# The chunk states of a decaying linear attention as one scan, another order of its last two rounds, and shorter passages between its stages

**Profiler page.** One profiled execution on the slowest core, in us unless ns is written; L12 is line 12 of the kernel. 1 busy time (PEld: TensorE's weight loads), 2 busy tenths in 40 slices (PEclk: granted clock), 3 DMA queues, 4 the chain that ended last, 5 costly groups with the idle time before them and its releaser, 6 DMA issues. The chain is left out here.

```text
span 904.2 us, 16339 instructions
## 1 busy us (share of the span) xinstructions
PE 873.4 (97%) x5725; PEld 780.5 (86%) x5725; DVE 435.5 (48%) x828; ACT 321.8 (36%) x709; POOL 283.8 (31%) x279
## 2 busy tenths in 40 slices
PE   7999998889999999999999999999999999999994
PEld 5888887778898998998988999999999999999894
DVE  7889899662223223222224545445445445445442
ACT  4576665523222323222222233223223223223221
POOL 3235665355635674375617102001001001001001
PEclk9999999799999999999999999999999999999998
DMA  9977775668877878747617002002002002000000
GB/s 154 171 133 142 163 156 151 226 218 288 255 244 247 289 252 255 253 118 222 177 53 228 18 0 71 1 1 71 1 1 70 1 1 70 1 1 36 1 1 35
DMA packets 140975, 107.92 MB, mean 119 GB/s; under 512 B 103354, under 2 KB 129074, under 8 KB 140898
## 3 DMA queue, kind: packets, MB, share of 16 engines
q0 software_dynamic: 25696, 66.09, 23.0%
q1 hardware_dynamic: 115202, 40.79, 20.3%
HBM read 89.51 MB, written 17.35 MB: 118 GB/s over the span
## 5 line engine op out<-in xcount | busy, mean ns | idle before, releaser
L1427 POOL DMA_INDIRECT out<-of,idi x24 | 23.6, 983 | 370.1 <-DVE of L1513 305.4
L1247 PE MATMUL bank<-WX,hdTh 128*128 (+1 forms) x496 | 130.7, 345 | 3.0 <-DVE hdTl L1300 1.7
L1471 PE MATMUL bank<-xT_h,wi_h 128*128 128x512 f32 x288 | 114.2, 396 | 0.0
L1471 PE MATMUL bank<-xT_l,wi_h 128*128 128x512 f32 x288 | 113.6, 395 | 0.0
L1471 PE MATMUL bank<-xT_h,wi_l 128*128 128x512 f32 x288 | 113.4, 394 | 0.0
L1531 ACT ACTIVATE ee<-bank 128x512 f32<-128x512 f32 x96 | 57.3, 597 | 148.7 <-PE bank L1471 144.8
L1553 DVE TENSOR_SCALAR em<-ee 128x512 f32<-128x512 f32 x96 | 43.1, 449 | 136.6 <-ACT ee L1531 134.4
L1233 PE MATMUL bank<-WX,xdTh 128*128 (+1 forms) x372 | 99.6, 403 | 2.9 <-ACT xdTh L1273 1.4
L1534 ACT ACTIVATE g_h<-gg 128x512 fp32r<-128x512 f32 x96 | 60.6, 631 | 114.2 <-DVE gg L1558 112.5
L1171 POOL TENSOR_TENSOR WX<-raw_w,WX 128x3072 fp32r<-128x3072 f32 x14 | 95.7, 6834 | 15.4 <-DMA WX<-moe_w 11.4
L1562 DVE TENSOR_TENSOR g_l<-gg,g_h 128x512 fp32r<-128x512 f32 x96 | 69.4, 722 | 60.2 <-ACT g_h L1534 59.3
(11 more groups left out here) (215 smaller groups left out, 1444.1 us busy)
## 6 DMA issues: line engine op xcount, KB each, us to landing
WX<-moe_w POOLq DMA_DIRECT2D x14, 1536.0 KB, 10.0
raw_w<-moe_w POOLq DMA_DIRECT2D x14, 1536.0 KB, 8.1
xd<-sorted_x SPq DMA_DIRECT2D x31, 193.0 KB, 5.1
sorted_y<-yd SPq DMA_DIRECT2D x31, 192.5 KB, 4.3
xg<-sorted_y SPq DMA_DIRECT2D x6, 770.0 KB, 4.4
nat_a<-alpha SPq DMA_DIRECT2D x32, 144.0 KB, 3.4
nat_k<-k SPq DMA_DIRECT2D x32, 144.0 KB, 3.3
nat_q<-q SPq DMA_DIRECT2D x32, 144.0 KB, 4.4
```

What stands on the lines that cost most here:

```text
L1247: last = pe.matmul(y_out(t)[:, 0:DM], hdT[a][:, k * P:(k + 1) * P], WX[:, bass.ds(off + (b * WE + KD * F + k * DM), DM)], start=(k == 0 an ...
L1471: last = pe.matmul(bank[4 + i % 2][:, :], a[:, k, w], b[:, k, :], start=(k == 0 and m == 0), stop=(k == KD - 1 and m == 2))
```

**Timings so far.**

| What | Value |
|---|---|
| median of 3 runs | 904.02 us (901.72 to 905.69) |
| the profiled execution | 905.82 us, its span 904.2 us |
| TensorE busy over the span | 873.4 us (97%) |
| VectorE, ScalarE, GpSimd busy over the span | 435.5, 321.8, 283.8 us |
| 90 to 120 us (attention): TensorE, VectorE busy | 28.96, 27.09 us of 30 |
| 150 to 180 us (out of attention): TensorE busy, mean granted clock | 25.09 us of 30, 0.83 |
| 300 to 450 us (experts): TensorE busy | 150.00 us of 150 |
| 870 us to the end: TensorE busy | 22.89 us |

**Computes.**

```python
# q, k, v: (4, 8, 768, 48), alpha the same, between 0.8 and 1.0; float32
for t in range(S):
    state = alpha[:, :, t, :, None] * state + np.einsum('bhd,bhe->bhde', k[:, :, t], v[:, :, t])
    y[:, :, t] = np.einsum('bhd,bhde->bhe', q[:, :, t], state)
x = y.transpose(0, 2, 1, 3).reshape(3072, 384)

# eight experts, w1 (8, 384, 1024), w2 (8, 1024, 384)
logits = normed(x) @ normed(expert_emb).T / tau
expert_idx = np.argmax(logits, axis=1)
gate_w = softmax(logits)[np.arange(N), expert_idx]
for e in range(E):
    mask = expert_idx == e
    out[mask] = gate_w[mask, None] * (np.maximum(x[mask] @ w1[e], 0.0) @ w2[e])

# dense layer, w_in (384, 2048), w_out (2048, 384)
h = out @ w_in
g = np.where(h > 0.0, h, np.exp(np.minimum(h, 0.0)) - 1.0)
return g @ w_out
```

**Change tried.** The states: the five scaled products of a pair now lie in one tile, with the chunk as the innermost index, and VectorE makes all states with one scan over 240 elements in place of four operations; GpSimd writes the decays of the chunks to a tile `carry` of the same shape (`Gz`), with a zero where a new row begins. Both halves of `Ys` wait for the scan. The last two rounds have an order of their own on TensorE, VectorE and ScalarE: the scan before the second decay scan and `Qh` of the last round, the scores and `KV` of the last round with nothing between. The routing of the last batch but one goes to the scatters sooner, and three of them stand at the head of GpSimd's list. The first expert's upper weights are made by ScalarE (`V0`, `V1`) instead of VectorE (`W2`). The ladder of small table steps is split in two around tile 1's split; TensorE reads the position of a tile one tile ahead (`K`). In the last group of the dense layer the products of the last two parts are made in another order of tiles, and the copies of tiles 0 and 2 go to ScalarE, those of 1 and 3 to VectorE. The last waits for the output are SyncE's.

```diff
         gam = [at(f"gam{u}", [P, C], where=a_at) for u in range(2)]
+        carry = [at(f"carry{u}", [P, D, C - 1], where=a_at) for u in range(2)]
...
         causal = at("causal", [P, P], where=a_at)
-        st = [at(f"st{u}", [P, C, D], where=a_at) for u in range(2)]
-        std = [at(f"std{u}", [P, C, D], where=a_at) for u in range(2)]
+        st = [at(f"st{u}", [P, D, C - 1], where=a_at) for u in range(2)]
+        std = [at(f"std{u}", [P, D, C - 1], where=a_at) for u in range(2)]
...
         ROUND_VE = (("G", 1), ("Kh0", 1), ("Kh1", 1), ("M0", 0), ("R", 1), ("F", 1), ("LA", -1), ("Qh0", 1), ("Qh1", 1),
-                    ("S2", 0), ("S3", 0), ("S4", 0), ("S5", 0))
+                    ("S5", 0))
...
                     ("Yn1", -1), ("Ln1", -1), ("St1", 0), ("St2", 0), ("St3", 0), ("St4", 0), ("St5", 0), ("yT0", 0))
-        ROUND_PO = (("Gm", 1), ("M1", 0), ("Za", 2), ("Zm", 2))
+        ROUND_PO = (("Gm", 1), ("M1", 0), ("Gz", 1), ("Za", 2), ("Zm", 2))
...
         SOON = ({"S5": ("Rl", "Rx", "Dl")}, {"R": ("Rc", "Rb", "Ro"),
-                                             "S5": ("Rs", "Rn", "Rw", "Rd", "Y0", "Y1", "Y2", "Y3", "Y4", "Y5", "Y6", "Y7",
-                                                    "Rp", "Rr", "Ng", "Nk")}, {"Kh1": ("Ns", "Nt", "Nr"), "Qh1": ("Y8",)})
+                                             "S5": ("Rs", "Rn", "Rw", "Rp", "Rr", "Ng", "Nk", "Rd", "Y0", "Y1", "Y2", "Y3", "Y4",
+                                                    "Ns", "Nt", "Nr", "Y5", "Y6", "Y7")}, {"Qh1": ("Y8",)})
...
         PARTIAL = BATCHES - 1
-        X_STEPS, P_STEPS = 4, 9
+        X_STEPS, P_STEPS = 3, 9
...
                         ("Tq0", 1), ("Tq1", 1), ("Yi0", 0), ("Yi1", 0), ("Ys0", 0), ("Ys1", 0)]
+            if n == PAIRS - 2:
+                out_ = [(x, n) for x in ("KT0", "KT1")] + [("Tk1", n + 1), ("A0", n), ("A1", n), ("YN0", n - 1), ("YN1", n - 1),
+                                                           ("KV", n), ("Tq1", n + 1)]
+                out_ += [(x, n) for x in ("Yi0", "Yi1", "Ys0", "Ys1")] + [("Tq0", n + 1)]
+            if n == PAIRS - 1:
+                out_ = [(x, n) for x in ("KT0", "KT1", "A0", "A1", "KV")] + [("YN1", n - 1)]
+                out_ += [(x, n) for x in ("Yi0", "Yi1", "Ys0", "Ys1")] + [("YN0", n - 1)]
...
             out_ = with_route(ROUND_VE, ROUTE_VE, n)
-            sums = [(f"S{i}", n) for i in range(2, C)]
+            sums = [("S5", n)]
             if n == PAIRS - 1:
-                out_ = [("M0", n), ("M1", n), ("W2", 0)] + sums + [("W0", 0), ("LA", n - 1), ("W1", 0),
-                                                                   ("NM", PARTIAL), ("N0", PARTIAL), ("N1", PARTIAL)]
+                out_ = [("M0", n), ("M1", n)] + sums + [("W0", 0), ("W1", 0), ("LA", n - 1),
+                                                        ("NM", PARTIAL), ("N0", PARTIAL), ("N1", PARTIAL)]
+            if n == PAIRS - 2:
+                out_ = [("M0", n)] + [(x, n + 1) for x in ("G", "Kh0", "Kh1")] + [("LA", n - 1)] + sums
+                out_ += [(x, n + 1) for x in ("R", "F", "Qh0", "Qh1")] + [("Y8", PARTIAL - 1)]
...
             if n == PAIRS - 2:
-                behind("Ln1", ("SP", PARTIAL * C))
+                behind("Ln1", *[("SP", PARTIAL * C + j) for j in range(2)])
+                behind("St5", *[("SP", PARTIAL * C + j) for j in range(2, C - 1)])
             if n == PAIRS - 1:
-                behind("Kt1", *[("SP", PARTIAL * C + j) for j in range(1, 3)])
-                behind("St5", *[("SP", PARTIAL * C + j) for j in range(3, 5)])
+                out_ = [(x, n - 1) for x in ("yT1",)] + [("Kt0", n), ("Kt1", n), ("V0", 0)] + [(f"St{i}", n) for i in range(1, C)]
+                out_ += [("Yn1", n - 1), ("Ln1", n - 1), ("V1", 0), ("SP", TT - 1), ("yT0", n)]
             if n == PAIRS:
-                behind("yT1", ("SP", PARTIAL * C + 5), ("SM", PARTIAL))
+                behind("yT1", ("Yn0", n - 2), ("Ln0", n - 2), ("SM", PARTIAL))
...
                 elif b == PARTIAL - 1 and r == 1:
-                    out_ += roots + [(f"X{i}", b) for i in range(X_STEPS)]
+                    out_ += roots
                 elif b == PARTIAL - 1 and r == 2:
-                    out_ += [("SC", b * C + j) for j in range(C)]
+                    out_[0:0] = [("SC", b * C + j) for j in range(HC)]
+                    out_ += [("SC", b * C + j) for j in range(HC, C)] + [(f"X{i}", b) for i in range(X_STEPS)]
...
                     2, (f"H{last}",))
-        acE = Steps(sem("acE"), ["E0", "G0"] + [f"O{t}" for t in range(1, GT, 2)]
+        acE = Steps(sem("acE"), ["E0", "G0"] + [f"O{t}" for t in range(0, GT, 2)]
...
                     + ["X0", f"E{last}", "X1", "X2", f"G{last}"], 2)
-        veE = Steps(sem("veE"), ["M0", "G0"] + [f"O{t}" for t in range(0, GT, 2)] + ["L0"]
+        veE = Steps(sem("veE"), ["M0", "G0"] + [f"O{t}" for t in range(1, GT, 2)] + ["L0"]
...
                     pe.wait_ge(s_v[u], n // 2 * 32 + 32)
-                    acA.wait(pe, "Ln0", n - 1)
+                    if n < PAIRS - 1:
+                        acA.wait(pe, "Ln0", n - 1)
...
                 if kind == "Ys":
-                    acA.wait(pe, "St1", n)
-                    veA.wait(pe, "S5" if i else "S2", n)
+                    veA.wait(pe, "S5", n)
...
                             rows = slice(DP * h, DP * h + D)
-                            last = pe.matmul(y_bank(n, i)[rows, m * P:(m + 1) * P], std[u][rows, c, :],
+                            last = pe.matmul(y_bank(n, i)[rows, m * P:(m + 1) * P], std[u][rows, :, c - 1],
...
                         acA.wait(pe, "C1", n + 1)
+                    elif n == PAIRS - 2:
+                        veA.wait(pe, "M1", n + 1)
...
                     acA.wait(ve, f"St{i}", n)
-                    veA.wait(ve, f"S{i - 1}", n)
+                    poA.wait(ve, "Gz", n)
                     peA.wait(ve, "Ys1", n - 2)
-                    return ve.scalar_tensor_tensor(out=std[u][:, i, :], in0=std[u][:, i - 1, :], scalar=gam[u][:, i:i + 1],
-                                                   in1=st[u][:, i, :], op0=ALU.mult, op1=ALU.add)
+                    return ve.tensor_tensor_scan(flat(std[u]), flat(carry[u]), flat(st[u]), 0.0, ALU.mult, ALU.add)
...
                 if name[0] == "W":
-                    if name == "W2":
-                        ve.wait_ge(s_raw0[0], 16)
-                        return ve.tensor_copy(parts_of(0)[0][:, W12[0]], raw[0][:, :])
...
                     else:
-                        veA.wait(ve, "W2", 0)
+                        acA.wait(ve, f"V{i}", 0)
...
                 kind, i, u = name[:2], int(name[-1]) if name[-1].isdigit() else 0, n % 2
+                if kind[0] == "V":
+                    ac.wait_ge(s_raw0[0], 16)
+                    cols = slice(i * KD * F // 2, (i + 1) * KD * F // 2)
+                    return ac.activation(parts_of(0)[0][:, cols], raw[0][:, cols], ACT.Copy)
                 if kind == "SM":
-                    acA.wait(ac, "Yn1", PAIRS - 2)
+                    acA.wait(ac, "Yn0", PAIRS - 2)
...
                     poA.wait(ac, "Gm", n)
-                    peA.wait(ac, "Ys1", n - 2)
                     veA.wait(ac, "S5", n - 2)
-                    return ac.activation((st if i > 1 else std)[u][:, i, :], bank[5][:, (i - 1) * D:i * D], ACT.Copy,
+                    return ac.activation(st[u][:, :, i - 1], bank[5][:, (i - 1) * D:i * D], ACT.Copy,
...
                 return po.tensor_scalar(rows0[:, :], rows_i[:, :], spread[0][:, 0:1], None, ALU.add)
-            if i == 2:
-                return po.tensor_copy(first[:, :], rows0[:, 0:2])
...
                     return po.memset(al[u][:, starts], 0.0)
+                if name == "Gz":
+                    poA.wait(po, "Gm", n)
+                    veA.wait(po, "S5", n - 2)
+                    return po.tensor_copy(carry[u][:, :, 1:], gam[u][:, 2:].unsqueeze(1).to_broadcast([P, D, C - 2]))
                 veA.wait(po, "G", n)
-                veA.wait(po, "S5", n - 2)
+                poA.wait(po, "Gz", n - 2)
...
         def pe_d(pe):
+            places = {}
             def position(t):
-                return pe.value_load(kth[0:1, t:t + 1], min_val=0, max_val=E - 1) if t >= EARLY else 0
-            def half_of(k):
-                return pe.snap(k % 2 * (2 * WE)) if not isinstance(k, int) else k % 2 * (2 * WE)
+                if t not in places:
+                    k = pe.value_load(kth[0:1, t:t + 1], min_val=0, max_val=E - 1) if t >= EARLY else 0
+                    places[t] = (k, pe.snap(k % 2 * (2 * WE)) if t >= EARLY else 0)
+                    places.pop(t - 2, None)
+                return places[t]
...
                     i = int(name[2])
-                    k_ = position(t)
+                    k_, off = position(t)
...
                         acD.wait(pe, f"Re{i}", t - 1)
-                    off = half_of(k_)
...
                 for name, t in steps:
```

(53 more changed lines are left out.)

**Forecast.** TensorE was taken to bound the kernel almost everywhere, VectorE a close second in attention. Terms of -3.4, -1.5, -0.9, -0.5, -0.5 and +0.8 us summed to -6.0 us, or 898.0 us, range 893.5 to 902.5.

**Effect.** Change in run time: -0.23%.

The changed kernel takes 900.83 us (median of 20 runs, 898.90 to 903.44); the kernel before, run beside it, 902.94 us (20 runs, 900.68 to 906.08). The ratio is 0.9977, its 95% interval 0.9966 to 0.9988: 2.1 us less. The profiled execution has a span of 900.8 us.

A forecast was written before the change was run, and what follows sets the result against it.

The forecast's parts named there:

- The reordered last two rounds: Passage out of attention: states ahead of VectorE's second scan, last scores at about 158.2 us instead of 161.59, -3.4 us.
- -1.5 us for the clock: Passage out of attention: less TensorE time at the lower clock, -1.5 us and not more, as three scatters precede GpSimd's mask.
- The steady rounds: Fourteen attention rounds: no gain, within 1 us in all; +0.8 us for extra waits entered the sum.
- Splitting the ladder: Table ladder: splitting it takes about -0.9 us of the 1.73 us gap at 193 us.
- Reading the positions ahead: Gap at 198.53 us: earlier loading of positions takes -0.5 us of it.
- The sooner tile in the last group: Last group: tile 0 ends three matmuls sooner, and so does its chain of scatters, -0.5 us.
- The rival: Last attention round: casts waiting for weights hold everything behind 3 to 4 us; half-round products cost 0.3 us per round; slower: 0.07.

**Why the prediction was wrong: the passage gave nothing, and the gain came from a step that it didn't price.**

The forecast was 898.0 us, that is 6 us less than the 904.02 us at hand; measured were 2.1 us less, 900.83 us, inside the range that was given and a third of the change that was forecast. That it lies inside the range is owed to a gain of some 2.3 us that the forecast didn't have.

**The main cause of what was measured.** The change wins at the end of the kernel and between its stages, and spends most of it in attention. Moving the last waits for the output from GpSimd to SyncE is alone worth about 2.3 us: with them put back, and all else as changed, the kernel took 903.68 us, 1.0002 times the kernel before (0.9990 to 1.0013), against 0.9977 for the changed kernel. In the traces the stretch from the start of the last scatter to the end is 7.9 us in every kernel in which GpSimd waits and 6.0 us in every one in which SyncE does, so 1.9 us of the 2.3 are seen in place. The forecast named this move nowhere and gave it no time.

**The reordered last two rounds, forecast at -3.4 us and -1.5 us for the clock: about nothing.** This is the step that failed. It took TensorE's wait for the states, 1.95 us, as what set the passage out of attention, and put the last scores at 158.2 us; they ran at 163.81 us (161.59 before the change). The traces show three limits right behind that wait. First, the three scatters put at the head of GpSimd's list held its mask, and TensorE waited 1.94 us for the mask instead. The forecast saw that gap but charged it only against the clock, which was no better: 0.77 on average from 150 to 180 us, against 0.83 before. Second, the token rows: with those scatters behind the mask TensorE ran its last scores at 160.63 us instead of 163.81, then waited 3.11 us for the load of the first token rows, issued at 169.54 us, and the kernel took 901.35 us, no less. The rows wait for the scatters, which share the DMA engines with 3 MB of the first expert's weights. That the weights are what delays them is shown by loading the second half of them behind the rows: the rows' load went out at 166.64 us, 2.6 us sooner, and TensorE no longer waited for it. But then it waited 3.67 us for ScalarE, which had waited 5.01 us for those weights, and the kernel took 901.43 us. The Trainium skill, "DMA: Bandwidth & Descriptors", section "Issuing engines are not separate DMA queues", says that DMAs started by different engines run on the same 16 DMA engines and interleave; the trace agrees, since SyncE's weights held up GpSimd's scatters by those 2.6 us.

Third, ScalarE: its copy of the first hidden values stands behind a step of the last batch's routing, which waits for VectorE, and VectorE for GpSimd's roots of the token norms (1.87 and 1.74 us in the two kernels that follow). Where TensorE came to it early it waited there: 2.25 us with the positions read late, where the clock had stayed full up to that wait, and 2.12 us with the last waits put back on GpSimd. The products behind that copy start at 180.47 to 183.53 us in the six kernels that have the new order, and at 179.87 us in the kernel before with only the scan put in, which has the old order of these rounds, behind steady rounds of the same length, and a dip of the clock as well (0.78 from 158 to 162 us). So the new order brought nothing up to there. The rows of that kernel and, below, of the one with the positions read late:

```profile
179.87 0.47 PE L1237 MATMUL bank<-WX,xdTh 128*128 128x512 f32 x1 [0.32 <-ACT hd L1286]
```

```profile
180.50 2.28 PE L1255 MATMUL bank<-WX,xdTh 128*128 128x512 f32 x6 [2.25 <-ACT hd L1305]
```

The scatters weren't much sooner either. The first went out at 153.43 us against 153.71 before, since it waits for a late routing step of its batch, a reciprocal that now ended at 152.64 us (153.42 before), and the sixth went out later, at 163.54 us against 161.08, with the mask between them. The order of the experts, which starts the weights, came at 152.91 us instead of 149.24. With the scatters behind the mask, putting the old order of the routing back too started the weights 1.4 us sooner and left the rows' load at 169.5 us, so this order alone isn't the limit.

**The steady rounds, forecast at +0.8 us: +1.9 to +2.1 us.** The direction was right, the size was off. The forecast let the scan end near 146.7 us and all twenty state products at 147.8 us, as before; but twenty of them took 1.30 us in the kernel before, so by its own numbers they end at 148.0. Eight of them used to run while VectorE was still summing, so that only twelve (0.86 us) stood behind the last sum; now twenty (1.34 us) do, and the scan ends only 0.1 to 0.2 us sooner than the sums did, as it has to wait for all five copies. Eight of the fourteen rounds up to the 15th decay scan so grew by 0.3 to 0.5 us (one from 9.95 to 10.31 us), all fourteen together by 2.1 us (128.86 to 130.98 us). The scan put alone into the kernel before made it 905.01 us, 1.0023 times that kernel. With the four sums kept and only the early start of those eight products taken away the kernel took 909.88 us and that round 10.50 us, so the lost overlap is the cost and the scan a partial repayment. VectorE's 2.4 us of freed work in 30 us bought nothing, as TensorE was the bound engine; on that the forecast was right.

**The passages.** Splitting the ladder was forecast at -0.9 us: the gap fell by 0.7 us (1.73 to 1.02). Reading the positions ahead was forecast at -0.5 us at 198.5 us, where the gap didn't move (0.80 to 0.79 us, it was a wait for a copy of ScalarE). It paid at places that the forecast didn't name: 0.6 us at 205 us and 0.75 us near 472 us, and with the positions read late again the kernel took 902.03 us, 1.1 us more, which by itself isn't clear of the intervals. The sooner tile in the last group was forecast at -0.5 us: from the same products of the group before (at 825.43 us before the change, at 824.51 after it) to the first scatter of the last group it is 67.12 us before and 66.49 after, -0.6 us. Counted from the first scatter of the group before it is -0.8 us (63.98 to 63.18), as that scatter follows these products 0.17 us later in the changed kernel. The ladder and the last group weren't run by themselves; these are distances in the traces.

**The sum.** -2.3 (end wait), -1.1 (positions), -0.6 (last group), -0.7 (ladder) and +1.9 (scan) make -2.8 us; the measured -2.1 us leaves +0.7 us for the reordered rounds, or +0.3 us with the 1.9 us that the traces show for the end wait. That last figure is a remainder, of the size of the intervals, and the old order of these rounds wasn't run with the rest of the change.

**The rival, 906 us by way of ScalarE's casts in front of the state copies, did not come.** The first cast ended at 165.66 us, and the state copies began at 168.03, behind the products that they copy.

**What to carry to other kernels.**

An operation that does several small steps at once saves time on its engine and gives up the overlap inside the steps: before joining them, look for who starts on the first partial result, and whether the engine that is relieved is the one that bounds the stage. When a wait on the critical path is to be removed, list what becomes ready next and when (here a mask, then rows from DMA, then a copy behind another engine's routing): the gain is the distance to the second limit, not the length of the wait. And look at what lies behind the last instruction of the kernel; which engine holds the final wait may be worth more than a round of reordering.

**What the runs showed of the hardware.**

- A final wait for scattered output cost 1.9 us more on GpSimd than on SyncE: 7.9 against 6.0 us from the start of the last scatter to the end, in nine traces without an exception. What GpSimd does in these 1.9 us no row shows.
- The dip of TensorE's clock isn't the same each time the same steps run. Behind the same 1.94 us wait for the mask the granted clock was 0.50 until about 173 us in the changed kernel's profile, was 0.50 too but back at 1.00 by 164 us with the last waits put back on GpSimd, and was 1.00 throughout 150 to 180 us with the positions read late; up to that point the three kernels run the same steps. The first transposes of token rows were at 176.04, 171.85 and 172.14 us. The windows of the changed kernel and, below, of the kernel with late positions:

```profile
158.00:162.00 4.00, 3.19 (x33) 2.58 (x34) 3.12 (x3) 1.03 (x4) 3.79 (x3) 0.70 1.00 371
162.00:166.00 4.00, 4.00 (x28) 3.67 (x30) 1.63 (x5) 2.67 (x4) 2.91 (x6) 0.50 1.07 399
166.00:170.00 4.00, 4.00 (x40) 3.46 (x40) 2.38 (x6) 1.52 (x8) 0.00 (x0) 0.50 0.32 120
```

```profile
158.00:162.00 4.00, 3.08 (x40) 2.58 (x40) 3.67 (x4) 1.75 (x7) 3.83 (x4) 1.00 1.01 368
162.00:166.00 4.00, 3.90 (x65) 3.53 (x66) 2.65 (x7) 2.85 (x8) 2.99 (x7) 1.00 1.06 397
166.00:170.00 4.00, 3.78 (x51) 3.37 (x48) 3.68 (x3) 3.83 (x12) 0.00 (x0) 1.00 0.41 151
```

  At 0.50, 1.2 GHz, 24 products took 2.94 us, at 1.00, 2.4 GHz, 1.61 us. One profile of a passage that can dip is thus no measure of it: 4 us between executions are more than the 2.1 us that the whole change brought. Not all of it lasts, as an engine that comes early may wait later: at the products behind ScalarE's first copy 2.4 to 3.0 us of it were left.
- VectorE and GpSimd hold each other up. The state scan took 1.94 us at 157.33 us, beside GpSimd's decay product and mask, and 0.66 us with the scatters put behind the mask, when the mask was done and GpSimd issued a scatter; the mask took 2.40 us at 143.87 us, beside the second decay scan, and 0.88 us elsewhere:

```profile
157.33 1.94 DVE L749 TENSOR_TENSOR_SCAN std<-carry,st 128x240 f32<-128x240 f32 x1 [0.50 <-ACT st L945]
...
157.71 0.22 POOL L1068 TENSOR_TENSOR gam<-a,suf 128x6 f32<-128x6 f32 x1
157.87 0.88 POOL L1044 TENSOR_SCALAR_AFFINE_SELECT asb<-asb 128x768 f32<-128x768 f32 x1
```

  The Trainium skill, "SBUF — State Buffer", section "Who interferes with whom", says that a VectorE instruction with two inputs in SBUF contends with a GpSimd instruction that reads SBUF; the scans have two such inputs, and the trace agrees, with a factor of 2.9 (1.94 / 0.66).
